# The first tile's turned copies and squares on ScalarE, and an earlier weight conversion

## The edit

In the attention woven into the first tile (A = 1), the copy of the turned probabilities out of PSUM goes from VectorE to ScalarE, at the same item. In the first tile's four pairs (n < 4), VectorE's one operation s * t * t on the second f tile is replaced by two ScalarE operations, a square and a copy scaled by s, right behind the relu. The conversion of the third weight pair goes from items 21 to 24 to items 17 to 20; the load of the fourth weight pair, which is tied to it, is issued at item 22 instead of 26.

```diff
--- before.py
+++ after.py
@@ -171,6 +171,7 @@
         c22_added = sem("c22_added")
         c11_act = sem("c11_act")
         act_done = [sem("act_done0"), sem("act_done1")]
+        squared = sem("squared")
         value_ready = [sem("value_ready0"), sem("value_ready1")]
         g_hi_ready = [sem("g_hi_ready0"), sem("g_hi_ready1")]
         g_ready = [sem("g_ready0"), sem("g_ready1")]
@@ -198,7 +199,7 @@
             return ITEMS * (N_PASS * (w // DUETS) - DUETS)
 
         def in_at(w):
-            return (0, 5, 21, 31)[w] if w < DUETS else turn_of(w) + (20, 38, 66, 86)[w % DUETS]
+            return (0, 5, 17, 31)[w] if w < DUETS else turn_of(w) + (20, 38, 66, 86)[w % DUETS]
 
         def out_at(w):
             return (5, 20, 39, 50)[w] if w < DUETS else turn_of(w) + (36, 58, 83, 98)[w % DUETS]
@@ -586,6 +587,12 @@
                                                accum_out=den[:, v, hd, c:c + 1])
                 ins.then_inc(probs_exp, 1)
 
+            def quad_turned_copy(A, v):
+                act.wait_ge(probsT_ready, QUADS * A + v + 1)
+                act.wait_ge(context_ready, QUADS * A + v - SLOTS + 1)
+                nc.scalar.activation(probsT[:, v % SLOTS].rearrange("p (b u) q -> p b u q", b=2), turned_at(A, v),
+                                     ACT.Copy).then_inc(probsT_copied, 1)
+
             def quad_copy(A, v):
                 act.wait_ge(context_ready, QUADS * A + v + 1)
                 if v == 0 and A > 0:
@@ -626,6 +633,13 @@
                     nc.scalar.activation(th[:, n % 2, 1], t, ACT.Tanh).then_inc(act_done[1], 1)
                 else:
                     nc.scalar.activation(t, t, ACT.Relu).then_inc(act_done[1], 1)
+
+            def square_c2(n):
+                t = t_sb[:, n % 2, 1]
+                act.wait_ge(act_done[1], n + 1)
+                nc.scalar.activation(t, t, ACT.Square).then_inc(squared, 1)
+                act.wait_ge(squared, n + 1)
+                nc.scalar.activation(t, t, ACT.Copy, scale=s_ap).then_inc(value_ready[1], 1)
 
             def act_c12(n):
                 act.wait_ge(c12_added, n + 1)
@@ -685,6 +699,8 @@
                         act_c11(n)
                     if i == 10:
                         act_c2(n)
+                        if n < DUETS:
+                            square_c2(n)
                     if i == 12:
                         g_his(n, 1)
                         act_c12(n)
@@ -692,6 +708,9 @@
                         for c in range(4):
                             for v in due(S_AT, A, at, 2 + c):
                                 quad_exp(A, v, c)
+                        if A == 1:
+                            for v in due(T_AT, A, at, 1):
+                                quad_turned_copy(A, v)
                         for v in due(C_AT, A, at, 1):
                             quad_copy(A, v)
                     if g > 0 and at in DRAIN_AT and DRAIN_AT[at] % 2 == 0 and (g - 1) // TILES % 2 == 0:
@@ -880,7 +899,7 @@
                         add_c22(n)
                     if i == 9:
                         add_c21(n)
-                    if i == 10:
+                    if i == 10 and n >= DUETS:
                         value(n, 1)
                     if i == 11:
                         add_c12(n)
@@ -893,8 +912,9 @@
                             quad_peak(A, v)
                         for v in due(N_AT, A, at):
                             quad_norm(A, v)
-                        for v in due(T_AT, A, at, 1):
-                            quad_turned_copy(A, v)
+                        if A > 1:
+                            for v in due(T_AT, A, at, 1):
+                                quad_turned_copy(A, v)
                     if g > 0 and at in DRAIN_AT and (DRAIN_AT[at] % 2 == 1 or (g - 1) // TILES % 2 == 1):
                         drain(g - 1, DRAIN_AT[at])
                     if ITEMS * n + i in in_lo_at:
```

## What the kernel has to compute

```python
# attention: 8 heads, chunks of 32 queries, 16 keys to the left, 8 to the right, 8 memory keys
scores = scale * np.matmul(q_c, k_full.transpose(0, 1, 3, 2))
scores = scores - np.max(scores, axis=-1, keepdims=True)
a = np.exp(scores)
a = a / (np.sum(a, axis=-1, keepdims=True) + 1e-09)
out[:, :, c_start:c_end] = np.matmul(a, v_full)
...
# first wide layer
h = x @ w_in
r = np.maximum(h, 0.0)
g = s * (r * r) + b
x = g @ w_out
# second wide layer
h = x @ w_in
g = h - np.tanh(h)
return g @ w_out
```

## The kernel as it stood

| | |
|---|---|
| median of 3 runs | 1118.34 us (1116.05 to 1119.01) |
| profiled execution, its time | 1119.47 us |
| profiled execution, its span | 1117.7 us |
| TensorE matmul busy, whole span | 1093.1 us (98%) |
| VectorE busy, whole span | 767.8 us (69%) |
| ScalarE busy, whole span | 501.0 us (45%) |
| 45 to 65 us: TensorE, VectorE, ScalarE busy | 17.39, 14.22, 12.88 of 20 us |
| 65 to 85 us: TensorE, VectorE, ScalarE busy | 18.65, 13.49, 10.32 of 20 us |
| 150 to 200 us: TensorE, VectorE, ScalarE busy | 49.79, 33.56, 25.66 of 50 us |

### One profiled run, no edit

One profiled execution on the slowest core, in us unless ns is written; L12 is line 12 of the kernel. 1 busy time (PEld: TensorE's weight loads), 2 busy tenths in 40 slices (PEclk: granted clock), 3 DMA queues, 4 the chain that ended last, 5 costly groups with the idle time before them and its releaser, 6 DMA issues. The chain is left out here.

```text
span 1117.7 us, 23775 instructions
## 1 busy us (share of the span) xinstructions
PE 1093.1 (98%) x9504; PEld 970.7 (87%) x9504; DVE 767.8 (69%) x1440; ACT 501.0 (45%) x1225; POOL 113.1 (10%) x132
## 2 busy tenths in 40 slices
PE   6899999999999999999999999999999999999998
PEld 5678888888899999999898898999988889989987
DVE  5767676766678767667688766666677676666664
ACT  6655455555556434334345434334345434334331
POOL 2340000000024300000024300000013300000000
PEclk9999999999999999999999999999999999999999
DMA  7645344444123321221133221011022331231221
GB/s 277 207 154 189 110 157 129 145 138 144 65 95 114 132 114 39 76 114 38 76 133 113 95 76 39 38 76 39 38 95 91 118 114 38 76 114 38 77 76 38
DMA packets 28670, 112.74 MB, mean 101 GB/s; under 512 B 3088, under 2 KB 3216, under 8 KB 21648
## 3 DMA queue, kind: packets, MB, share of 16 engines
q1 hardware_dynamic: 28272, 111.16, 27.4%
q10 hardware_dynamic: 288, 0.07, 0.0%
HBM read 79.76 MB, written 31.46 MB: 100 GB/s over the span
## 5 line engine op out<-in xcount | busy, mean ns | idle before, releaser
L469 PE MATMUL h_ps<-x_hi,up_hi 128*128 128x256 f32 x1344 | 386.2, 287 | 6.8 <-DVE t_sb L777 1.7
L471 PE MATMUL h_ps<-x_hi,up_lo 128*128 128x256 f32 x1344 | 380.9, 283 | 0.0
L470 PE MATMUL h_ps<-x_lo,up_hi 128*128 128x256 f32 x1344 | 380.6, 283 | 0.0
L469 PEld LDWEIGHTS h_ps<-x_hi,up_hi 128*128 128x128 f32 x1344 | 256.0, 190 | 36.5 <-issue 6.0
L470 PEld LDWEIGHTS h_ps<-x_lo,up_hi 128*128 128x128 f32 x1344 | 256.5, 191 | 16.8
L471 PEld LDWEIGHTS h_ps<-x_hi,up_lo 128*128 128x128 f32 x1344 | 256.3, 191 | 0.0
L488 PE MATMUL acc_ps<-g_hi,down_hi 128*128 128x512 f32 x384 | 153.3, 399 | 0.5 <-DVE g_lo L822 0.5
L489 PE MATMUL acc_ps<-g_lo,down_hi 128*128 128x512 f32 x384 | 151.6, 395 | 0.0
L493 PE MATMUL acc_ps<-down_lo,g_hi 128*128 128x512 f32 x384 | 151.5, 395 | 0.0
L492 PE MATMUL acc_ps<-down_hi,g_hi 128*128 128x512 f32 x384 | 151.3, 394 | 0.0
L490 PE MATMUL acc_ps<-g_hi,down_lo 128*128 128x512 f32 x384 | 149.7, 390 | 0.0
(11 more groups left out here) (97 smaller groups left out, 1571.7 us busy)
## 6 DMA issues: line engine op xcount, KB each, us to landing
qkv_sb<-qkv_in SPq DMA_DIRECT2D x80, 320.0 KB, 4.2
x_raw<-x_scratch SPq DMA_DIRECT2D x18, 1024.0 KB, 4.8
part_scratch<-y SPq DMA_DIRECT2D x12, 1024.0 KB, 3.8
y<-part_scratch SPq DMA_DIRECT2D x12, 1024.0 KB, 4.7
in_raw<-w_up_in SPq DMA_DIRECT2D x16, 512.0 KB, 3.5
out_raw<-w_down_in SPq DMA_DIRECT2D x16, 512.0 KB, 4.4
x_scratch<-x_raw SPq DMA_DIRECT2D x6, 1024.0 KB, 8.4
x_scratch<-y SPq DMA_DIRECT2D x6, 1024.0 KB, 3.8
```

Source lines behind the costliest of these rows:

```text
L469: pe.matmul(h, wh, xh, start=(k == 0 and prod in OPENS), stop=False, skip_group_check=True)
L470: pe.matmul(h, wh, xl, start=False, stop=False, skip_group_check=True)
L471: mm = pe.matmul(h, wl, xh, start=False, stop=(k == 1), skip_group_check=True)
```

## Expected

TensorE was taken to bound the kernel, the change acting only in the first of 24 tile passes; +1.3 (first pair) - 1.0 (second) + 0.6 (third) gave +0.9 us, or 1119.2 us, range 1116.6 to 1121.2 us.

## Timing with the edit

New time over old: 1.0036, so close to no change.

The change makes the kernel slower by a little: 1120.47 us (median of 7 runs, 1120.11 to 1125.1) against 1117.33 us (7 runs, 1116.05 to 1119.01); ratio 1.0036, 95% interval 1.0020 to 1.0051.

What follows compares the result with a forecast made beforehand.

Steps and rivals of the forecast that it cites:

- The first pair: First tile, first pair: square and scaling ahead of the last exponentials delay g's rounding and the first down product, +1.3 us.
- The third pair's loss of 0.6 us: Third pair: turned copy queues behind relu, square and scaling, beginning near 71.4 instead of 70.83 us; 0.6 us lost.
- The fourth: Fourth pair: turned copy stands behind a conversion waiting for its transfer until 81.16; up to 0.6 us, mostly hidden by lateness.
- the second pair: Second pair: VectorE, relieved of conversions, a square and a copy, ends most of the transpose's 1.1 us wait; about 1 us back.
- The term of -1.0 us: Second pair's share of the sum: about 1 us back from the transpose's wait of 1.1 us.
- The prediction's own way to a slower end: All four pairs: every copy waits on ScalarE's queue, 1.3 us each, nothing given back, 1123.5 us; chance of slower 0.05.

## Looking back

### Why the prediction was wrong

**The cause.** What makes the change slower is where the square and its scaling stand in ScalarE's order of work: right behind the relu, ahead of operations that TensorE waits for sooner. With the squares left on VectorE and the copies and the conversion changed, the kernel took 1116.55 us, 1.2 us less than before; with the whole change it took 3.1 us more than before (3.7 us when measured again). With the same squares moved behind the exponentials and the third turned copy, two items later, it took 1118.28 us, 3.1 us less than the change on the same chip.

**No change was forecast, at +0.9 us; the time was +3.1 us.** 1120.47 us lies inside the range of 1116.6 to 1121.2 us, but the forecast of a time within 0.3%, which had a chance of 0.89, fails: the ratio is 1.0036, and its interval begins at 1.0020. That the range holds is in part luck: it was built on 1118.34 us, the median of three runs of the kernel before, and on the 1117.33 us of seven runs the same sum gives 1118.2 us.

**What held.** The first down product was to start near 43.7 us instead of 42.45, behind square and scaling: it started at 43.60. The first pair was put at +1.3 us; with that pair's square alone moved, the kernel before became 1.8 us slower (0.6 to 2.7 us by the interval). The third pair's loss of 0.6 us by the copy behind relu, square and scaling was near: its context waited 0.89 us after the change and 0.38 before. The fourth, taken as hidden, cost 0.2 to 0.3 us: its context waited 0.22 us in the first profile of the change and 0.31 in the second, and not at all before.

**The step that failed** is the second pair: "VectorE has lost the conversions, a square and a copy, and most of the transpose's 1.1 us wait goes: about 1 us back". The wait grew. The timeline of the second pair after the change (start, duration, engine, line, operation; the bracket is the idle time and what ended it):

```profile
57.08 0.63 ACT L635 ACTIVATE t_sb<-t_sb 128x512 f32<-128x512 f32 x1 [0.29 <-DVE t_sb L811]
...
57.74 0.63 ACT L640 ACTIVATE t_sb<-t_sb 128x512 f32<-128x512 f32 x1
...
58.41 0.72 ACT L642 ACTIVATE t_sb<-t_sb,sb_sb 128x512 f32<-128x512 f32 x1
...
59.04 0.29 ACT L585 ACTIVATE probs<-att_ps,neg_max 128x64 f32<-128x64 f32 x1
...
59.75 0.64 DVE L744 TENSOR_SCALAR den_eps<-den 128x8 f32<-128x8 f32 x1 [1.29 <-ACT probs L585]
...
60.66 1.05 DVE L749 TENSOR_TENSOR probs<-probs,rden 128x512 f32<-128x512 f32 x1
...
61.77 0.66 PE L418 MATMUL att_ps<-ident,probs 128*128 128x128 f32 x4 [1.77 <-DVE probs L749]
```

The same transpose before the change, and in a second profile of the change, from running the same kernel again:

```profile
56.84 0.66 PE L417 MATMUL att_ps<-ident,probs 128*128 128x128 f32 x4 [1.09 <-DVE probs L730]
...
57.19 0.66 PE L418 MATMUL att_ps<-ident,probs 128*128 128x128 f32 x4 [1.37 <-DVE probs L749]
```

The last chunk of exponentials (L585) comes behind square and scaling. VectorE, freed of its work, stands idle for 1.29 us until that chunk is done, and the transpose waits 1.77 us instead of 1.09 (1.37 in the second profile of the change). With the copies and the conversion changed but no square moved it waited 0.33 us, and 1.36 us with the squares of the last three pairs moved: most of the relief that the prediction counted was there, and the same queue that it had priced in the first pair took it away. It asked what VectorE had lost, and not what VectorE would now wait for. The term of -1.0 us should have been about +0.3 (1.37 against 1.09) to +0.7 us (1.77 against 1.09). The prediction's own way to a slower end named ScalarE's queue, but had every turned copy wait there; the first pair's rounding of g and the second pair's exponentials cost more.

**The sum by parts.** Copies and conversion -1.2 us, first pair's square +1.8 us, the other three +2.2 us: +2.8 us, beside 3.1 and 3.7 us measured for the whole.

**The clock.** In the first profile of the change TensorE ran at 1.2 GHz from 45 to 55 us, behind an idle stretch of 2.57 us, which looks like the cause. It isn't the main one: with that idle time filled by added products, the clock stayed at full speed from 36 us on and the time was still 1120.15 us, 2.4 us above the kernel before on the same chip, and a second profile of the change, with a mean granted clock of 0.97 from 45 to 55 us, belongs to a run of 1119.79 us, 2.1 us above the median of the kernel before. What is left, 0.8 us of the 3.1 us measured first and 1.3 us of the 3.7 us, may be the clock's or noise. The stretch may also account for part of the 4.6 us by which the first profiled run exceeded its own median; no run separates that.

### What to carry to other kernels

An operation moved to an engine with idle time is paid for by whatever stands behind it in that engine's order: list the next operations there, and for each the wait on the critical engine that it ends. An engine relieved of work gains nothing where its next operation waits for the engine that took the work over. Of a change in three parts, the one with the most busy time removed may be the one to drop: here two parts were worth 1.2 us together and the third cost about 4 us; moved two items later in the queue, the third cost about 1.8 us (+0.6 us against the kernel before, beside -1.2 us with no square moved).

### What the runs showed of the hardware that was not expected

- The granted clock in a profile and the pace of TensorE can disagree. In the profile of the kernel before, the column reads 1.00 from 28 to 38 us, yet the products of 256 columns start 0.21 us apart there and 0.12 us apart from 39 us on:

```profile
36.71 0.41 PE L470 MATMUL h_ps<-x_lo,up_hi 128*128 128x256 f32 x1
36.92 0.41 PE L471 MATMUL h_ps<-x_hi,up_lo 128*128 128x256 f32 x1
...
39.46 0.28 PE L471 MATMUL h_ps<-x_hi,up_lo 128*128 128x256 f32 x1
39.58 0.28 PE L469 MATMUL h_ps<-x_hi,up_hi 128*128 128x256 f32 x1
```

  The Trainium skill, "TensorE: Matmul & The Clock Gate", section "Seeing it yourself", warns that the clock's trace events have been seen to be unreliable; this trace agrees. The starts of the rows give the pace where the column does not.
- The mean granted clock did not order the runs: of the change's 8 later runs, the three at 0.998 took 1121.59 to 1122.6 us and the four at 0.995 took 1119.67 to 1121.14 us, but the one at 0.992 took 1122.82 us.
- One fused operation of VectorE (s * t * t, 0.75 us) became two of ScalarE, 0.63 and 0.72 us, 1.35 us in all, while the turned copy out of PSUM took 0.58 us on ScalarE and 0.68 us on VectorE. The Trainium skill, "Trainium Architecture — The Big Picture", section "The five engines, in one table", says that ScalarE is not for simple arithmetic, with VectorE up to about three times as fast per element; the square as a whole agrees in direction (0.75 against 1.35 us), the copy of 512 float32 columns out of PSUM does not.
